# Attention output left unnormalised, its inverse row sums applied to token blocks in the FFN

## The chip, the cores and the metric

The kernel runs on one core of a Trainium2 chip. The metric is the device time of one execution in microseconds (us), lower is better. The time shown for a kernel is the median of its runs.

## What is computed

Three layers are chained, all in f32:

1. Sparse attention: 4 batches, 8 heads, 576 positions, 64 per head. `scores = q k^T / 8`; a score under its row's maximum minus `tau` is dropped; the rest goes through `exp(score - max)`; each row is divided by its sum plus 1e-9 and multiplied by `v`.
2. An FFN on 2304 tokens of 512: `h = x w_in` (2048 wide), `g = h - tanh(h)`, `y = g w_out`.
3. A mixture of 8 experts, top 1: each token goes to the expert with its largest logit, through `relu(x w1) w2` (1024 wide), and is scaled by two gate values.

## The kernel before

The program writes out the instruction stream of each engine by hand, with semaphores between them; nothing reorders it. It has three stages.

**Attention** runs in 8 iterations (`ITERS`). One iteration holds two pairs of heads, `s` = 0 and 1; a pair is two heads side by side in the 128 partitions. An iteration has 9 groups (`GROUPS`), of two query tiles of 128 rows each (`a` = 0, 1): groups 0 to 3 are pair 0, group 4 (`NK`) takes the 64 remaining rows of both heads of both pairs, groups 5 to 8 are pair 1. Matmuls use f32 operands split in a rounded high part and a low part (`khi`, `klo`, and q high and low stacked in `qst`).

- TensorE (`group`, L677) does in this order: scores of tile 0 of group g (L611; 4 matmuls, 8 in group 4, in each tile), the 4 transposes of tile 0 of group g-1 (L624), scores of tile 1, the products with v of group g-2 (L648), the 4 transposes of tile 1 of g-1, then the shared tail transpose and the broadcast of the inverse sums into PSUM (`transposes_tail`, L634: L639, L642, L645). The score tiles are two PSUM buffers, one for each `a`: scores of group g wait for the mask of the same `a` in group g-1 (L614).
- VectorE (`group`, L1064): row maximum of tile 0 (L1021), sum plus epsilon of the group before (L1037), threshold 0 (L1026), reciprocal (L1042), row maximum 1, threshold 1, mask 0 (L1032), normalising the output of group g-2 (L1054, L1060), mask 1. A threshold is one `scalar_tensor_tensor` on 128x2 that makes both the mask's limit and the bias of the exponential.
- ScalarE: two exponentials (L891, scale 1/8 in the instruction), then copies of the transposed tiles from PSUM (L900, L903).
- GpSimd: for each pair it issues the loads of the rounded q and k (L384, L386) once the pair's buffers are free of TensorE's reads (L383), waits for the data, subtracts to get the low part of q (four instructions, L395) and of k (four, L402), and after pair 1 splits two pieces of `w_in` (L430). It also issues the loads of `w_in` and `w_out` (L421).
- SyncE: loads of the raw q and k, of v and `w_in`, and the stores of the attention output to DRAM (`stores`, L296).

**FFN**: 6 blocks of 384 tokens, 16 steps `f` each. In a step TensorE does `hidden` (L709, 12 matmuls) and, two steps behind, `down` (L741, 9 matmuls); ScalarE the tanh (L925), VectorE three operations (`gelu_free`, L1106). The tokens of a block are loaded twice, as f32 by SyncE and rounded by GpSimd (`load_x`, L264), and GpSimd subtracts the two (`split_x`, L486). In block 0, VectorE also splits `w_out` (`split_wout`, L1100), whose pieces SyncE loads from L320 on.

**Experts**: tiles of 128 routed rows, not touched by the change, except that some scratch tiles of the routing table lie elsewhere.

Of the kernel before, what the change touches and what calls it, by code (L numbers as in the profile page):

```python
# [27 lines left out]
def build(nc, qk, v_main, v_tail, tau, w_in, w_out, w_gates, w_experts, out):  # L28
# [9 lines left out]
    P = 128  # L38
# [42 lines left out]
    x_dram = nc.dram_tensor("x_t", [BATCHES, PER_BATCH, P, SEQ], f32, kind="Internal").ap()  # L81
    routed = nc.dram_tensor("routed", [E * REGION, ROW], f32, kind="Internal").ap()

    with ExitStack() as whole:
# [20 lines left out]
        table = sb("table", [1, 256], i32)  # L105

# [18 lines left out]
        probt = [sb1(f"probt{r}", [P, 2, NK * P]) for r in range(3)]  # L125
        tailt = [sb1(f"tailt{r}", [P, 3 * P]) for r in range(3)]
        xpair = [sb1(f"xpair{s}", [P, SEQ]) for s in range(2)]
        win_raw = [sb1(f"win_raw{s}", [P, WCH]) for s in range(2)]
        tau_sb = sb1("tau_sb", [P, 1])
        cmul, cadd = sb1("cmul", [P, 2]), sb1("cadd", [P, 2])  # L130
        rowmax_sb, thr = sb1("rowmax_sb", [P, 2]), sb1("thr", [P, 2, 2])
        rowsum, rowsum_eps = sb1("rowsum", [P, 2, 2]), sb1("rowsum_eps", [P, 2])
        rinv = sb1("rinv", [P, 2])
# [30 lines left out]
        t_cmp, s_cmp, s_sel = sb2("t_cmp", [1, E, TOKENS // P]), sb2("s_cmp", [1, SLOTS, E]), sb2("s_sel", [1, SLOTS, E])  # L164
        l_cmp, l_sel = sb2("l_cmp", [1, SLOTS, E - 2]), sb2("l_sel", [1, SLOTS, E - 2])
        s_load, s_exp, s_before, s_row, s_tmp = (sb2(n, [1, SLOTS]) for n in ("s_load", "s_exp", "s_before", "s_row", "s_tmp"))
# [22 lines left out]
        pt = [psum[:, 4 + a, :] for a in range(2)]  # L189
        tl, ot = psum[:, 6, :], psum[:, 7, :]  # L190
# [13 lines left out]
        eps_ready, rinv_ready = sem("eps_ready"), sem("rinv_ready")  # L204
        transposed, copied, pv_ready, norm_ready, x_stored = sem("transposed"), sem("copied"), sem("pv_ready"), sem("norm_ready"), sems("x_stored", 2)
        phase1_done = sem("phase1_done")
        x_loaded, xhi_loaded, x_split = sems("x_loaded", 2), sems("xhi_loaded", 2), sem("x_split")
# [54 lines left out]
        LAST_OF_PAIR = (NK, GROUPS - 1)  # L262

        def load_x(engine, into, k, loaded):  # L264

            for n in range(2):
                t = k % 3 * TB + n * (TB // 2)
                engine.dma_start(into[:, :, n * (TB // 2):(n + 1) * (TB // 2)],
                                 x_dram[k // 3 * 2 + t // SEQ].rearrange("c p n -> p c n")[:, :, t % SEQ:t % SEQ + TB // 2]).then_inc(loaded, 16)
# [3 lines left out]
        def _(sp):  # L273
# [13 lines left out]
            sp.dma_start(tau_sb[:, :], tau.to_broadcast([P, 1])).then_inc(tau_loaded, 16)  # L287
# [8 lines left out]
            def stores(it, more):  # L296
# [6 lines left out]
                for s in range(2):  # L303
                    done = GROUPS * it + LAST_OF_PAIR[s] + 1
                    if more:
                        sp.wait_ge(pv_ready, done)
                        load_v(s, 2 * it + 2 + s)
                    sp.wait_ge(norm_ready, done)
                    sp.dma_start(x_pairs[2 * it + s], xpair[s][:, :]).then_inc(x_stored[s], 16)

            x_pairs = x_dram.rearrange("b c p n -> (b c) p n")
# [5 lines left out]
            load_x(sp, x_lo[0].bitcast(f32), 0, x_loaded[0])  # L317
# [1019 lines left out]
```

## Time and profile before

| | us |
|---|---|
| median of 3 runs | 1089.21 (1087.46 to 1091.64) |
| the profiled execution | 1092.08 |
| its span, first to last instruction | 1090.5 |
| TensorE busy | 1024.0 (94%) |
| VectorE busy | 553.1 (51%) |
| GpSimd busy | 402.6 (37%) |
| ScalarE busy | 333.8 (31%) |

The rows further down come from the profile of that execution. Times are counted from the start of its span. A share of the whole span mixes three stages, so a row is read with the stage that it belongs to: attention up to about 330 us, the FFN up to about 725, the experts after that. A busy time of TensorE counts from a matmul's issue to its modelled end; matmuls overlap, so the distance between starts tells the pace.

### The profile page before, as it was taken

To read this page: it belongs to the slowest core of one execution; us is meant where nothing else is said; L and a number is where in the kernel's file an instruction comes from. 1 tells how busy PE (TensorE), PEld (TensorE's weight loads), DVE (VectorE), ACT (ScalarE), POOL (GpSimd) and SP (SyncE) were. 2 spreads that over 40 slices of the span, in tenths; PEclk is the share of its full clock that TensorE was granted. 3 is DMA by queue.
4 is the path that set the end of the run, shared out by engine and by line. 5 is a ranking of instruction groups with operands and counts; after the bars stand their busy time and mean duration, and the time that the engine had idled before them with its cause. 6 is when DMAs were issued, how large, how long until landed. Compare 5 with 4: busy or idle time off the path is not lost.

```text
span 1090.5 us, 21877 instructions
## 1 busy us (share of the span) xinstructions
PE 1024.0 (94%) x6809; PEld 879.8 (81%) x6810; DVE 553.1 (51%) x1423; ACT 333.8 (31%) x621; POOL 402.6 (37%) x410
## 2 busy tenths in 40 slices
PE   3999999999999999999999999998399999999894
PEld 3788888888888989989898898997288888888783
DVE  3899999999985543434334434343323222232221
ACT  2666666666661111121111111212022222222120
POOL 5546354454622010120200301004576665757540
PEclk9999999999999999999999999999599999999998
DMA  7675656567425250030300300005698778787510
GB/s 220 188 239 150 204 177 208 163 200 222 147 51 147 68 145 1 21 67 1 87 0 0 87 0 29 1 1 200 204 412 308 250 240 275 247 263 241 192 69 19
DMA packets 60929, 156.53 MB, mean 144 GB/s; under 512 B 10590, under 2 KB 22878, under 8 KB 56800
## 3 DMA queue, kind: packets, MB, share of 16 engines
q1 hardware_dynamic: 34688, 74.51, 22.0%
q0 software_dynamic: 23184, 76.05, 21.6%
q10 hardware_dynamic: 3024, 5.53, 1.6%
q8 instruction: 21, 0.34, 0.1%
q14 instruction: 12, 0.10, 0.0%
HBM read 139.78 MB, written 17.59 MB: 144 GB/s over the span
## 4 chain that ended last, share of the span: by engine, by line
PE 75%; DVE 12%; DMA 5%; issue 3%; POOL 1%; POOLq 1%; ACT 0%; SPq 0%; DVEq 0%
PE psum L718 18%; PE psum L726 17%; PE psum L860 10%; PE psum L840 9%; PE psum L620 7%; PE psum L667 5%; DVE rowmax_sb L1021 4%; DVE prob L1032 4%; PE psum L631 4%; DMA w_sb<-w_experts 2%; PE psum L645 1%; PE psum L771 1%; PE psum L850 1%; DVE thr L1026 1%; DMA out<-y_out,y_tok 1%
## 5 line engine op out<-in xcount | busy, mean ns | idle before, releaser
L543 POOL TENSOR_TENSOR w_sb<-w_raw,w_sb 128x1024 f32 (+1 forms) x64 | 150.8, 2386 | 90.7 <-DMA w_sb<-w_experts 90.7
L1110 DVE TENSOR_TENSOR g<-psum,tanh 128x384 f32<-128x384 f32 x96 | 53.4, 557 | 231.3 <-ACT tanh L925 231.2
L891 ACT ACTIVATE prob<-psum,thr 128x576 f32<-128x576 f32 x144 | 106.8, 742 | 127.2 <-DVE thr L1026 127.2
L925 ACT ACTIVATE tanh<-psum 128x384 f32<-128x384 f32 x96 | 47.2, 492 | 292.4 <-PE psum L718 292.4
L718 PE MATMUL psum<-x_hi,win_hi 128*128 128x384 f32 x384 | 132.5, 345 | 1.3 <-DVE g L1110 1.3
L718 PE MATMUL psum<-x_hi,win_lo 128*128 128x384 f32 x384 | 129.2, 336 | 0.0
L718 PE MATMUL psum<-x_lo,win_hi 128*128 128x384 f32 x384 | 128.9, 336 | 0.0
L620 PE MATMUL psum<-klo,qst 128*128 128x288 f32 x320 | 104.8, 344 | 25.3 <-POOLq L462 15.7
L519 POOL DMA_INDIRECT routed<-rows,slot x18 | 19.2, 1066 | 294.4 <-DVE slot L1180 290.8
L840 PE MATMUL psum<-w_sb,xt_hi 128*128 x368 | 119.3, 405 | 2.8 <-DVE xt_lo L1256 2.3
L860 PE MATMUL psum<-w_sb,ht_hi 128*128 x368 | 116.6, 398 | 4.5 <-DVE ht_lo L1262 4.0
L1021 DVE TENSOR_REDUCE rowmax_sb<-psum 128x1 f32<-128x576 f32 x144 | 108.7, 755 | 23.7 <-PE psum L620 23.7
L1032 DVE SCALAR_TENSOR_TENSOR prob<-psum,thr,prob 128x576 f32<-128x576 f32 x144 | 116.5, 809 | 0.4
L726 PE MATMUL psum<-wout_hi,g_lo 128*128 128x512 f32 x288 | 114.0, 396 | 0.0
L726 PE MATMUL psum<-wout_lo,g_hi 128*128 128x512 f32 x288 | 113.6, 394 | 0.0
L726 PE MATMUL psum<-wout_hi,g_hi 128*128 128x512 f32 x288 | 112.6, 391 | 0.9 <-DVE g_lo L1115 0.6
L620 PEld LDWEIGHTS psum<-klo,qst 128*128 128x128 f32 x320 | 61.7, 193 | 40.1 <-DVE prob L1032 17.8
L631 PE MATMUL psum<-ident,prob 128*128 128x128 f32 x576 | 91.6, 282 | 0.3 <-ACT probt L900 0.3
L620 PE MATMUL psum<-khi,qst 128*128 128x288 f32 x320 | 90.9, 300 | 0.0
L840 PEld LDWEIGHTS psum<-w_sb,xt_hi 128*128 128x128 f32 x368 | 68.6, 191 | 18.7 <-issue 3.7
L860 PEld LDWEIGHTS psum<-w_sb,ht_hi 128*128 128x128 f32 x368 | 68.2, 190 | 18.5 <-issue 5.2
L667 PE MATMUL psum<-probt,vm 128*64 128x128 f32 (+1 forms) x1280 | 80.6, 269 | 0.5 <-ACT tailt L903 0.5
(149 smaller groups left out, 1806.5 us busy)
## 6 DMA issues: line engine op xcount, KB each, us to landing
w_raw<-w_experts SPq DMA_DIRECT2D x64, 512.0 KB, 4.8
w_sb<-w_experts POOLq DMA_DIRECT2D x32, 1024.0 KB, 9.4
raw<-qk SPq DMA_DIRECT2D x16, 640.0 KB, 5.1
khi<-qk POOLq DMA_DIRECT2D x16, 640.0 KB, 5.3
qst<-qk POOLq DMA_DIRECT2D x16, 576.0 KB, 4.4
xr<-routed ACTq DMA_DIRECT2D x21, 257.0 KB, 5.2
raw<-qk SPq DMA_DIRECT2D x16, 288.0 KB, 4.2
x_t<-xpair SPq DMA_DIRECT2D x16, 288.0 KB, 2.2
```

Source lines behind the costliest of these rows:

```text
L543: pool.tensor_tensor(w_sb[:, columns(o + EW, CH)], raw_part[:, n * CH:n * CH + CH], w_sb[:, columns(o, CH)], ALU.subtract).then_inc(wlo_re ...
L620: last = pe.matmul(score[a][:, half, :], q_stationary(s, h, t), k[:, h, o:o + HALF], start=j == 0, stop=j == len(terms) - 1)
L631: last = pe.transpose(pt[a][:, k * P:k * P + P], prob[g % 3][:, o + k * P:o + k * P + P], ident[:, :])
L667: last = pe.matmul(ot[a * HD:a * HD + HD, out_at:out_at + width], st, mv, start=k == 0, stop=k == NK)
L718: last = pe.matmul(hps[f % 2], w[:, o:o + P], x[:, c, :], start=c == 0 and n == 0, stop=c == DC - 1 and n == 2)
L726: last = pe.matmul(yps[j], g[f % 4][:, t], w[:, f * D:f * D + D], start=f == 0 and n == 0, stop=f == FC - 1 and n == 2)
L840: last = pe.matmul(h3[b], x[:, c * P:c * P + P], w_sb[:, bass.ds(o + lo, BANK)], start=c == 0 and n == 0, stop=c == DC - 1 and n == 2)
L860: last = pe.matmul(y3, h[:, f * P:f * P + P], w_sb[:, bass.ds(o + lo, D)], start=f == 0 and n == 0, stop=f == EC - 1 and n == 2)
L891: act.activation(two(prob[g % 3][:, a * SEQ:a * SEQ + SEQ]), score[a], ACT.Exp, bias=thr[:, a, 1:2], scale=SCALE).then_inc(exp_ready, 1)
L1021: dve.tensor_reduce(rowmax_sb[:, a:a + 1], score[a], AX.XY, ALU.max).then_inc(max_ready, 1)
L1032: dve.scalar_tensor_tensor(tile, score[a], thr[:, a, 0:1], tile, ALU.is_ge, ALU.mult, accum_out=rowsum[:, a, 0:1]).then_inc(prob_ready, 1)
L1110: dve.tensor_tensor(g_sb[f % 2][:, :], hps[f % 2], tanh_sb[f % 2][:, :], ALU.subtract).then_inc(g_ready, 1)
```

## The change

- q is multiplied by 1/8 once it is split: by GpSimd, one `tensor_scalar` over 128x1152 for each pair (for the first pair by ScalarE and VectorE). GpSimd's four subtractions on q become one instruction over 64x1152.
- VectorE keeps the negated row maxima, with `tau` beside them; they are the bias of the exponentials directly. One `tensor_reduce` makes both thresholds of a group. Epsilon, reciprocal and normalising leave the group.
- Row sums of all tiles are kept in columns. Once per iteration, epsilon is added (in group 1 of the next iteration), TensorE transposes the sums behind the scores of tile 0 of group 2, VectorE takes the reciprocal, and SyncE stores it to DRAM in four DMAs, after a wait for it.
- TensorE's group is scores 0, scores 1, transposes (4, then 5 with the tail), products with v. The broadcast of the inverses is gone.
- ScalarE copies two units per group (512 and 640 columns) and also the unnormalised output (L1054 and L1060 are gone).
- In the FFN a block's tokens and their inverses (one row broadcast to 64 partitions) are loaded by SyncE in 6 DMAs. VectorE multiplies, ScalarE rounds, VectorE subtracts, in steps 3 to 12 of the block before; for block 0 GpSimd does it. GpSimd's `split_x` is gone.
- SyncE loads the first pieces of `w_out` behind the last stores of inverses.

```diff
+        inverse_dram = nc.dram_tensor("inverse", [BATCHES, PER_BATCH, 2, SEQ], f32, kind="Internal").ap()
...
-        def load_x(engine, into, k, loaded):
+        SUMS_AT = (2, 0)
+        X_PARTS = 6
+        def load_x(engine, k):
+            s = k % 2
             for n in range(2):
...
+                engine.dma_start(x_lo[s].bitcast(f32)[:, :, into],
+                                 x_dram[batch].rearrange("c p n -> p c n")[:, :, at]).then_inc(x_loaded[s], 16)
+                for a in range(2):
+                    engine.dma_start(x_hi[s].bitcast(f32)[a * HD:a * HD + HD, :, into],
+                                     inverse_dram[batch, :, a, at].unsqueeze(0).to_broadcast([HD, DC, TB // 2])).then_inc(x_loaded[s], 16)
+        X_SCALE, X_HIGH, X_LOW = (3, 5, 7, 11), (3, 5, 7, 11), (4, 6, 9, 12)
...
         # SyncE, stores(it, more)
-                    sp.wait_ge(norm_ready, done)
+                    sp.wait_ge(out_copied, done)
                     sp.dma_start(x_pairs[2 * it + s], xpair[s][:, :]).then_inc(x_stored[s], 16)
+                sp.wait_ge(rinv_ready, it + 1)
+                for s in range(2):
+                    o = s * 2 * (NK + 1)
+                    sp.dma_start(inverses[2 * it + s][:, 0:NK * P].rearrange("a (g n) -> g a n", n=P), rinv[o:o + 2 * NK, :]).then_inc(rinv_stored, 16)
+                    sp.dma_start(inverses[2 * it + s][:, NK * P:SEQ], rinv[2 * NK + s:2 * NK + s + 1, :].rearrange("p (a n) -> p a n", a=2)).then_inc(rinv_stored, 16)
...
             stores(ITERS - 1, False)
-            sp.wait_ge(norm_ready, GROUPS * ITERS)
-            for f in range(2):
-                sp.dma_start(wout_raw[f], w_out[:, f * D:f * D + D]).then_inc(woutraw_loaded[f], 16)
             sp.wait_ge(qklo_ready[0], 2 * ITERS)
             sp.wait_ge(qklo_ready[1], 2 * ITERS)
             sp.wait_ge(winlo_ready, 2 * ITERS)
+            for f in range(2):
+                sp.dma_start(wout_raw[f], w_out[:, f * D:f * D + D]).then_inc(woutraw_loaded[f], 16)
...
         # GpSimd, split_q
-                for a in range(2):
-                    for o in (0, HALF):
-                        q_low = qst[s][HD:P, a * KW + o:a * KW + o + HALF]
-                        last = pool.tensor_tensor(q_low, raw[s][HD:P, a * SEQ + o:a * SEQ + o + HALF], q_low, ALU.subtract)
-                last.then_inc(qklo_ready[s], 1)
+                q_low = qst[s][HD:P, :].rearrange("p (a n) -> p a n", a=2)[:, :, 0:SEQ]
+                pool.tensor_tensor(q_low, raw[s][HD:P, 0:2 * SEQ].rearrange("p (a n) -> p a n", a=2), q_low, ALU.subtract).then_inc(qlow_ready, 1)
+                pool.wait_ge(step_const, PHASE1_CONST)
+                pool.wait_ge(qlow_ready, 2 * it + s)
+                q = qst[s][:, :].rearrange("p (a n) -> p a n", a=2)[:, :, 0:SEQ]
+                pool.tensor_scalar(q, q, SCALE, None, ALU.mult).then_inc(qklo_ready[s], 1)
...
         # TensorE
+                if (g, a) == SUMS_AT and not isinstance(it, int):
+                    pe.wait_ge(eps_ready, it)
+                    last = pe.transpose(turned_sums, sum_eps[:, :], ident[:, :])
                 last.then_inc(scores_ready, 1)
...
                 scores(it, g, 0)
+                scores(it, g, 1)
                 if g >= 1 or not start:
                     transposes(*before(it, g, 1), 0)
-                scores(it, g, 1)
+                    transposes(*before(it, g, 1), 1)
                 if g >= 2 or not start:
                     times_v(*before(it, g, 2))
-                if g >= 1 or not start:
-                    transposes(*before(it, g, 1), 1)
-                if g >= 1 or not start:
-                    transposes_tail(*before(it, g, 1))
...
         # ScalarE
-                act.wait_ge(thr_ready, n + 1)
-                wait(act, transposed, 3 * (GROUPS * it + g - 2))
+                act.wait_ge(max_ready, n + 1)
+                wait(act, transposed, 2 * (GROUPS * it + g - 2))
                 act.activation(two(prob[g % 3][:, a * SEQ:a * SEQ + SEQ]), score[a], ACT.Exp,
-                               bias=thr[:, a, 1:2], scale=SCALE).then_inc(exp_ready, 1)
+                               bias=negmax[:, a, 0:1]).then_inc(exp_ready, 1)
...
+            act.wait_ge(qkhi_loaded[0], 32)
+            first_q = qst[0][:, :].rearrange("p (a n) -> p a n", a=2)[:, :, 0:SEQ]
+            act.activation(first_q, first_q, ACT.Copy, scale=SCALE).then_inc(q_scaled, 1)
...
         # VectorE
-                dve.tensor_reduce(rowmax_sb[:, a:a + 1], score[a], AX.XY, ALU.max).then_inc(max_ready, 1)
+                dve.tensor_reduce(negmax[:, a, 0:1], score[a], AX.XY, ALU.max, negate=True).then_inc(max_ready, 1)
...
+            def threshold(it, g):
+                dve.wait_ge(max_ready, TILES * it + 2 * g + 2)
+                dve.tensor_reduce(thr[:, :], negmax[:, :, :], AX.X, ALU.add, negate=True).then_inc(thr_ready, 1)
...
+            def add_eps(it):
+                dve.wait_ge(prob_ready, TILES * it + TILES)
+                dve.tensor_scalar(sum_eps[:, 0:TILES], rowsum[:, columns(TILES * it, TILES)], EPS, None, ALU.add).then_inc(eps_ready, 1)
+            def inverses(it):
+                wait(dve, rinv_stored, 64 * it)
+                dve.reciprocal(rinv[0:TILES, :], turned_sums[0:TILES, :]).then_inc(rinv_ready, 1)
...
+                if g == 1 and not start:
+                    add_eps(it - 1)
+                if (g, 0) == SUMS_AT and not start:
+                    dve.wait_ge(scores_ready, scores_seen(it, g, 0))
+                    inverses(it - 1)
                 row_max(it, g, 0)
-                if old:
-                    sum_eps(*before(it, g, 1))
-                threshold(it, g, 0)
-                if old:
-                    inverse(*before(it, g, 1))
                 row_max(it, g, 1)
-                threshold(it, g, 1)
+                threshold(it, g)
                 mask(it, g, 0)
-                if g >= 2 or not start:
-                    normalise(*before(it, g, 2))
                 mask(it, g, 1)
...
+            def x_scale(k, s, c, loaded):
+                dve.wait_ge(x_loaded[s], 16 * X_PARTS * loaded)
+                dve.wait_ge(x_split, DC * k + c - 1)
+                dve.tensor_tensor(x_sb[c % 2][:, :], x_lo[s].bitcast(f32)[:, c, :], x_hi[s].bitcast(f32)[:, c, :], ALU.mult).then_inc(x_scaled, 1)
+            def x_low(k, s, c):
+                dve.wait_ge(xhi_ready, DC * k + c + 1)
+                dve.tensor_tensor(x_lo[s][:, c, :], x_sb[c % 2][:, :], x_hi[s][:, c, :], ALU.subtract).then_inc(x_split, 1)
```

## Rows read from the trace of the kernel before

**Rows 1.** Busy us by stretch: length, PE, PEld, DVE, ACT, POOL, clock, DMA.
```profile
20.00:300.00 280.00, 272.44 (x2831) 227.85 (x2832) 259.24 (x736) 177.75 (x324) 144.77 (x202) 1.00 0.62 191
340.00:700.00 360.00, 359.39 (x1889) 324.78 (x1888) 147.72 (x352) 57.93 (x117) 42.11 (x46) 1.00 0.16 43
```
**Rows 2.** Chain that ended last, 164 to 182 us: start, us, what.
```profile
164.41 0.84 DVE prob L1032 x2
...
165.29 0.80 PE psum L620 x4
...
172.40 0.73 PE psum L620 x4
...
173.56 0.53 PE psum L620 x4
...
176.03 0.37 PE psum L645 x4
176.40 0.74 PE psum L620 x4
...
178.26 0.77 DVE rowmax_sb L1021
...
179.74 0.75 DVE prob L1032 x2
```
**Rows 3.** Timeline of GpSimd, one iteration of attention: start, us, instruction, [idle before].
```profile
190.73 0.73 POOL L384 DMA_DIRECT2D qst<-qk  x1 [4.81 <-PE psum L620]
...
196.74 3.08 POOL L395 TENSOR_TENSOR qst<-raw,qst 64x288 fp32r<-64x288 f32 x4 [4.72 <-DMA khi<-qk]
...
208.77 0.70 POOL L384 DMA_DIRECT2D qst<-qk  x1 [4.49 <-PE psum L620]
...
221.39 2.81 POOL L430 TENSOR_TENSOR win_lo<-win_raw,win_hi 128x256 f32 x4
229.03 0.73 POOL L384 DMA_DIRECT2D qst<-qk  x1 [4.83 <-PE psum L620]
```
**Rows 4.** Lines L1026 and L1037 by themselves: duration in ns, min/median/max.
```profile
L1026 DVE SCALAR_TENSOR_TENSOR thr<-cmul,rowmax_sb,cadd x144: 220/222/916, 17.9 to 323.6; 128x2 f32<-128x2 f32 x144
...
L1037 DVE TENSOR_REDUCE rowsum_eps<-rowsum x72: 145/147/157, 21.9 to 325.5; 128x2 f32<-128x4 f32 x72
```
**Rows 5.** Groups by line, 0 to 305 us: busy us, mean ns, idle before.
```profile
L891 ACT ACTIVATE prob<-psum,thr 128x576 f32<-128x576 f32 x134 | 99.4, 742 | 119.5 <-DVE thr L1026 119.5
...
L402 POOL TENSOR_TENSOR klo<-raw,khi 128x320 fp32r<-128x320 f32 x60 | 50.3, 870 | 1.2
```
**Rows 6.** Timeline of the start, 0 to 17 us.
```profile
3.00 0.56 POOL L436 MEMSET pad_rows<- 128x514 f32 x1
...
10.84 1.49 DVE L1083 TENSOR_TENSOR klo<-raw,khi 128x1280 fp32r<-128x1280 f32 x1 [10.84 <-DMA khi<-qk]
...
15.33 0.23 POOL L460 TENSOR_SCALAR cadd<-tau_sb 128x1 f32<-128x1 f32 x1
...
15.67 0.61 PE L620 MATMUL psum<-klo,qst 128*128 128x288 f32 x1 [15.67 <-POOLq L462]
```
**Rows 7.** Timeline of TensorE at the passage from attention to FFN.
```profile
329.92 0.44 PE L718 MATMUL psum<-x_hi,win_hi 128*128 128x384 f32 x1
...
335.64 0.44 PE L718 MATMUL psum<-x_hi,win_hi 128*128 128x384 f32 x1 [1.28 <-DVE g L1110]
```
**Rows 8.** SyncE's token loads for block 2; landing times in the FFN.
```profile
392.47 0.93 SPq L268 DMA_DIRECT2D x_lo<-x_t  x2
...
DMA to landing us min/median/max: 3.5/4.2/4.9
```
**Rows 9.** Timeline of the FFN's block 1: VectorE's casts, and GpSimd's split.
```profile
402.59 1.17 DVE L1113 CAST g_hi<-g 128x384 fp32r<-128x384 f32 x1
...
404.94 0.36 DVE L1113 CAST g_hi<-g 128x384 fp32r<-128x384 f32 x1
...
399.62 3.92 POOL L493 TENSOR_TENSOR x_lo<-x_lo,x_hi 128x384 fp32r<-128x384 f32 x4 [5.36 <-DMA x_hi<-x_t]
```

More of the change, by code:

```diff
@@ L105, in build @@
         table = sb("table", [1, 256], i32)
+        x_sb = [sb(f"x_sb{n}", [P, TB]) for n in range(2)]
         both = whole.enter_context(ExitStack())
@@ L188, in build @@
         score = [psum[:, 2 * a:2 * a + 2, 0:HALF] for a in range(2)]
-        pt = [psum[:, 4 + a, :] for a in range(2)]
-        tl, ot = psum[:, 6, :], psum[:, 7, :]
+        pt_all, ot = psum[:, 4:7, :].rearrange("p b n -> p (b n)"), psum[:, 7, :]
+        UNIT = (slice(0, NK * P), slice(NK * P, 2 * SEQ))
+        turned_sums = psum[:, 0, BANK - P:BANK]
+        assert HALF <= BANK - P and SCALE == 2.0 ** -3
         hps = [psum[:, b, 0:TB] for b in range(2)]
@@ L286, in _ @@
             load_qk(0, 0)
-            sp.dma_start(tau_sb[:, :], tau.to_broadcast([P, 1])).then_inc(tau_loaded, 16)
+            for a in range(2):
+                sp.dma_start(negmax[:, a, 1:2], tau.to_broadcast([P, 1])).then_inc(tau_loaded, 16)
             sp.wait_ge(qkhi_loaded[0], 32)
@@ L408, in split_qk @@
                 load_qk_hi(it, s)
-                if s == 1:
+                if s == 1 and not isinstance(it, int):
                     pool.wait_ge(qklo_ready[0], 2 * it + 2)
@@ L520, in scatter_rows @@
                                             in_=rows[:, j, :], in_offset=None).then_inc(scattered, 16)
-            for k in range(BLOCKS):
-                if k >= 1:
-                    scatter_rows(k - 1)
-                if k + 2 < BLOCKS:
-                    split_x(k + 2)
+            for k in range(BLOCKS - 1):
+                scatter_rows(k)
             def load_hi(e, s, part, pieces=(0, 1)):
@@ L909, in group @@
                     copies(*before(it, g, 1))
+                if g >= 2 or not start:
+                    copy_out(*before(it, g, 2))
+            act.wait_ge(qkhi_loaded[0], 32)
+            first_q = qst[0][:, :].rearrange("p (a n) -> p a n", a=2)[:, :, 0:SEQ]
+            act.activation(first_q, first_q, ACT.Copy, scale=SCALE).then_inc(q_scaled, 1)
             for g in range(GROUPS):
@@ L950, in gate_exponentials, with x_high, tokens_block @@
                 act.activation(zexp[:, :], zsum[:, :], ACT.Exp, scale=-1.0).then_inc(zexp_ready, 1)
-            def tokens_block(k, start):
+            def x_high(k, s, c):
+                act.wait_ge(x_scaled, DC * k + c + 1)
+                act.activation(x_hi[s][:, c, :], x_sb[c % 2][:, :], ACT.Copy).then_inc(xhi_ready, 1)
+            def tokens_block(k, s, start, more=True):
                 for f in range(FC):
                     tanh(k, f)
+                    if more and f in X_HIGH:
+                        x_high(k + 1, 1 - s, X_HIGH.index(f))
                     if not start:
@@ L1031, in mask @@
                 tile = two(prob[g % 3][:, a * SEQ:a * SEQ + SEQ])
-                dve.scalar_tensor_tensor(tile, score[a], thr[:, a, 0:1], tile,
-                                         ALU.is_ge, ALU.mult, accum_out=rowsum[:, a, 0:1]).then_inc(prob_ready, 1)
-            def sum_eps(it, g):
-                dve.wait_ge(prob_ready, TILES * it + 2 * g + 2)
-                dve.tensor_reduce(rowsum_eps[:, :], rowsum[:, :, :], AX.X, ALU.add).then_inc(eps_ready, 1)
-            def inverse(it, g):
-                dve.wait_ge(eps_ready, GROUPS * it + g + 1)
-                wait(dve, transposed, 3 * (GROUPS * it + g))
-                dve.reciprocal(rinv[:, :], rowsum_eps[:, :]).then_inc(rinv_ready, 1)
@@ L1064, in group @@
-            def group(it, g, start):
-                old = g >= 1 or not start
-                row_max(it, g, 0)
-                if old:
-                    sum_eps(*before(it, g, 1))
-                threshold(it, g, 0)
-                if old:
-                    inverse(*before(it, g, 1))
+                dve.scalar_tensor_tensor(tile, score[a], thr[:, a:a + 1], tile,
+                                         ALU.is_ge, ALU.mult, accum_out=rowsum[:, columns(n, 1)]).then_inc(prob_ready, 1)
@@ L1186, in tokens_block @@
                     gelu_free(k, f)
+                    if next_loaded is not None and f in X_SCALE:
+                        x_scale(k + 1, 1 - s, X_SCALE.index(f), next_loaded)
+                    if next_loaded is not None and f in X_LOW:
+                        x_low(k + 1, 1 - s, X_LOW.index(f))
                     if not start:
```

211 lines of the change are left out of this document (98 added, 113 removed).

## The prediction

> **What bounds the kernel now.** I read the busy time by stretch first [rows 1]. In attention TensorE is busy 272 of 280 us and VectorE 259: two engines near their limit. In the FFN TensorE is busy 359.4 of 360 us and VectorE 148, so work added there to VectorE and ScalarE has room. The granted clock is 1.00 in both. Then the chain that ended last, inside attention [rows 2]. It has two kinds of group. In one, the chain stays on TensorE, and the scores of the next group start exactly 4.00 us later (172.40 to 176.40): TensorE is the bound. In the other it crosses VectorE, as after 178.26, where a threshold holds the masks up. Across one iteration it comes to 38.3 us, from one load of pair 0 to the next on GpSimd (190.73 to 229.03) [rows 3], that is 4.25 a group, of which TensorE's own work explains 4.00 and a little more for group 4.
>
> Why the second kind exists is in the durations of single lines [rows 4]: a threshold takes 0.22 us but up to 0.92, while the `tensor_reduce` of the same 128x2 size stays between 0.145 and 0.157. Below, the same is seen to happen to a cast while GpSimd works.
>
> **TensorE's group.** The broadcast of the inverses goes: 0.37 us of the 4.00 [rows 2]. The other matmuls stay, in another order. A score block costs 0.73 after products and 0.53 after transposes, so a switch can cost 0.2; one switch of six goes. So a group costs 3.43 to 3.63 us; I take 3.63, since both score blocks now wait for masks.
>
> **The loop through VectorE.** Scores 1 of a group need mask 1 of the group before. Then: 0.04 to start, scores 0.80, row maximum 0.77 [rows 2], threshold as a reduce 0.15 [rows 4] with 0.04 for the semaphore before the scores, the maximum, the threshold and mask 0, mask 0 at 0.75 and mask 1 at 0.84 [rows 2]. Sum 0.80 + 0.77 + 0.15 + 0.75 + 0.84 + 0.15 = 3.46 us. The exponential of tile 1 takes 0.74 [rows 5] and runs beside threshold and mask 0 (0.98), so it does not lengthen this. VectorE loses sum, one threshold, reciprocal and normalising; ScalarE gains a copy of 128 columns and has 119 us of idle time at L891 to put it in [rows 5]. So the loop is just inside TensorE's 3.63, and what is late next on these two engines is TensorE itself.
>
> **An iteration by TensorE:** 9 x 3.63, plus the 8 more score matmuls of group 4 at 0.53/4 each, 1.06, plus about 0.3 (an estimate from one transpose and one wait, bounds 0.1 to 0.6) for transposing the sums and their reciprocal: 34.0 us.
>
> **GpSimd's loop.** One iteration has 4.49 + 4.83 us of waiting for TensorE to free the buffers [rows 3], so GpSimd needs 38.3 - 9.3 = 29.0. The change adds one scale of 128x1152 for each pair. No row has one. Low bound: a fill of 128x514 at 0.56 us, the same rate for 1152 columns, 1.26 us [rows 6]; the one `tensor_scalar` there, on one column, is 0.23, so a fixed cost is inside that. High bound: the two-input subtraction, 0.87 us for 320 columns [rows 5], so 3.13. I take 1.3, since it has one input and is nearer the fill. The four subtractions on q in one instruction cost the same 3.1. Loop: 31.6 us. Further, loads of pair 1 are issued in the old trace 4.5 us after those of `w_in` and `w_out`; when GpSimd no longer waits they stand right behind them in the same queue. That costs between 0 and those 4.5 us; I take 2. So 33.6 us, 0.4 under TensorE's 34.0: two loops nearly tie, and I take 34.0 for the iteration.
>
> **Queues moved past.** SyncE now waits for the reciprocals, which come in group 2 of the next iteration, ahead of the raw loads of q and k for the iteration after that. These are late by some 8 us, and GpSimd needs them only in the second half of the iteration: hidden. Without that cover it would be GpSimd's wait that grew.
>
> **The start.** TensorE's first matmul waits for GpSimd until 15.67 us [rows 6]. Now ScalarE scales q (two exponentials' worth of columns, 1.48 us by the exponential's row [rows 5]) beside VectorE's 1.49 on k from 10.84, and VectorE then takes 1152/1280 of 1.49, 1.34. First matmul at 13.7, a gain of 2.0. GpSimd also issues pair 1's loads at about 6 us, before pair 0's have landed; at worst that gives the 2.0 back.
>
> **The passage to the FFN.** Before, from the first matmul at 15.67 to the FFN's first at 329.92 [rows 7], 314.25 = 8 x 38.3 + 7.85, the rest being a slow first iteration and the drain. The drain loses two broadcasts of 0.37 and gains a transpose: 7.2. Then block 0: hidden step 2 waited 1.28 us for the first piece of `w_out` [rows 7]; four DMAs of inverses now stand ahead of it on SyncE, at 0.93/2 each [rows 8]: 1.9 more. Block 0's tokens are prepared on GpSimd after its last split: some 10 us (the subtractions alone are 3.92 [rows 9], a multiply the same, a copy half) plus 2.8 for `w_in`, against four groups and the drain, about 20: hidden. If GpSimd ran late, it would show at the first FFN matmul.
>
> **FFN blocks.** Loads: six DMAs at 0.46 and 4.9 to land [rows 8], 7.7 us, against 10.1 us from the issue at 392.47 to the first cast of the next block at 402.59 [rows 9], and the data is used three steps later. VectorE gains eight operations per block of some 0.6 us, and is idle for 59% of this stretch [rows 1]. Nothing.
>
> **Sum.** 13.7 + 8 x 34.0 + 7.2 = 292.9 against 329.92: 37.0 less; minus 1.9: 35.1. The profiled execution took 1092.08, so 1057.0; the median of the runs is 2.9 lower, so **1054 us**.
>
> **The rivals.**
>
> *GpSimd becomes the bound* (0.20). With the scale at 3.13 us its loop is 29.0 + 6.3 + 2 = 37.3, 3.3 x 8 = 26 us more: 1080; at 2.1 it is 35.2: 1064. For it: the tie above. Against: one input, not two.
>
> *VectorE's epsilon waits for GpSimd* (0.10). A cast took 1.17 us at 402.59 against 0.36 at 404.94; GpSimd's split ran from 399.62 to 403.54 [rows 9]. So an operation from SBUF to SBUF with one input was held too. Epsilon is such an operation, once per iteration, and GpSimd's subtraction on q is now 3.1 us in one piece. Epsilon comes about 6.4 us after the last scores of group 8 (3.63 - 0.73 - 0.53 = 2.4 of group 8, 3.63 of group 0, and a bit); the subtraction starts 6.0 after the load's issue [rows 3], later if the loads are. A full hit costs 7 x 3 = 21 us: 1075. Against: it needs GpSimd to be prompt, and the tie says that it is not. The Trainium skill, page "SBUF — State Buffer", section "SBUF: two separate sides", has the rule: VectorE and GpSimd share a port pair, and whichever starts first keeps it for its whole instruction. The held cast and the thresholds agree with it; by it alone the sum would be 1075, and the longer instruction speaks against the change.
>
> *Faster* (0.15). TensorE at 3.43 and no late loads: 9 x 3.43 + 1.36 = 32.2, 8 x 1.8 = 14 less: 1040.
>
> *The group does not shorten* (0.04). If both score blocks at the head of the group leave TensorE waiting some 0.5 us for mask 1, the group is 4.1 again, 8 x 9 x 0.47 = 34 more: 1088, no change.
>
> *Slower* (0.04). The scale on GpSimd is dearer than any row. It decides from an iteration of 34.0 + 35.1/8 = 38.4, so a scale of (38.4 - 31)/2 = 3.7 us. At twice the two-input price, 6.3, the loop is 43.6 and the time 1131. Against: no row of GpSimd's arithmetic is dearer per column than 2.7 ns.
>
> **How the numbers follow.** The forecast, with about 6 us either way, has 0.47. Its neighbours reach from 1040 to 1080, so the range is 1038 to 1076, which leaves out the two last rivals and the top of the first. A measurement of this kernel can tell about 0.5%, 5.4 us, from no change: faster 0.92, within 0.04, slower 0.04.
>
> **What would show it.** Right: score blocks 3.6 us apart with the chain on TensorE; first matmul near 13.7; FFN's first matmul near 293; GpSimd's scale near 1.3 us with little waiting for TensorE left; the FFN still 99% busy; a stall of about 3 us at hidden step 2. Wrong: TensorE waiting at a group's head for `qst` (GpSimd), epsilon longer than 1 us, or casts in the FFN waiting for token loads.

## The result, and the profile after

The changed kernel takes **1113.41 us** (1109.30 to 1115.31, 4 runs) against 1090.43 (1087.46 to 1091.65, 4 runs) of the kernel before: a ratio of 1.021, 95% interval 1.0173 to 1.0247. It is slower: the interval leaves out no change, though it reaches to both sides of 2%. The forecast was 1054, with a range to 1076: wrong in sign.

The profiled execution took 1113.85, so 56.9 more than the 1057.0 that the sum gave for a profiled one. TensorE's own records split this: first score matmul 15.03 (forecast 13.7), then an iteration each 40.8 us (mean of seven, 39.6 to 41.7; forecast 34.0), so the first FFN matmul comes at 341.45 in place of 292.9: +48.6. The FFN takes 437.9 against 426.5 before (forecast 428.4): +9.5. The rest is 1.2 shorter.

Busy time by stretch, kernel after (columns as in [rows 1]):

```profile
20.00:300.00 280.00, 245.00 (x2475) 218.64 (x2474) 202.44 (x446) 167.16 (x316) 171.34 (x158) 0.93 0.55 176
340.00:700.00 360.00, 350.73 (x1834) 317.07 (x1835) 157.88 (x385) 65.20 (x133) 13.43 (x18) 0.99 0.17 49
```

In attention TensorE fell from 272 to 245 of 280 us and VectorE from 259 to 202: neither is the bound any more. GpSimd rose from 145 to 171, and the granted clock fell from 1.00 to 0.93. In the FFN TensorE now has 9 us of holes.

GpSimd's timeline, one iteration, kernel after (answers to [rows 3]):

```profile
117.94 0.78 POOL L410 DMA_DIRECT2D qst<-qk  x1
118.72 0.56 POOL L412 DMA_DIRECT2D khi<-qk  x1
128.84 2.66 POOL L419 TENSOR_TENSOR qst<-raw,qst 64x1152 fp32r<-64x1152 f32 x1 [9.56 <-DMA khi<-qk]
131.67 3.12 POOL L423 TENSOR_SCALAR qst<-qst 128x1152 fp32r<-128x1152 f32 x1 [0.17 <-POOL qst L419]
134.78 3.29 POOL L429 TENSOR_TENSOR klo<-raw,khi 128x320 fp32r<-128x320 f32 x4
138.03 0.59 POOL L447 DMA_DIRECT2D win_hi<-w_in  x1
138.62 0.54 POOL L447 DMA_DIRECT2D wout_hi<-w_out  x1
139.15 0.73 POOL L410 DMA_DIRECT2D qst<-qk  x1
139.86 0.57 POOL L412 DMA_DIRECT2D khi<-qk  x1
147.43 2.65 POOL L419 TENSOR_TENSOR qst<-raw,qst 64x1152 fp32r<-64x1152 f32 x1 [7.00 <-DMA khi<-qk]
150.25 3.12 POOL L423 TENSOR_SCALAR qst<-qst 128x1152 fp32r<-128x1152 f32 x1 [0.18 <-POOL qst L419]
...
159.42 0.78 POOL L410 DMA_DIRECT2D qst<-qk  x1
```

The waits for TensorE ahead of the loads (4.81, 4.49, 4.83 in [rows 3]) are gone: no load has an idle time in front of it, so GpSimd is the bound. Two things fill its loop: the scale, 3.12 us each, and the waits for the loads themselves, 9.56 and 7.00 where the old trace had 4.72 [rows 3] for pair 0 and 4.90 for pair 1. SyncE's timeline, kernel after, shows what is under way beside pair 0's load at 117.94, and further down the end of its work for attention (`rows<-w_out` is the load of the first pieces of `w_out`, under the buffer's other name):

```profile
116.79 0.33 SPq L302 DMA_DIRECT2D win_raw<-w_in  x1
117.33 0.53 SPq L293 DMA_DIRECT2D raw<-qk  x1
118.06 0.44 SPq L294 DMA_DIRECT2D raw<-qk  x1
118.68 0.33 SPq L302 DMA_DIRECT2D win_raw<-w_in  x1
...
342.26 0.69 SPq L332 DMA_DIRECT2D inverse<-rinv  x1
...
345.09 0.82 SPq L350 DMA_DIRECT2D rows<-w_out  x2
```

TensorE's timeline, kernel after, at its three kinds of stop (once in an iteration, at hidden step 2 of block 0, between blocks 2 and 3):

```profile
138.31 0.60 PE L630 MATMUL psum<-klo,qst 128*128 128x288 f32 x1 [4.87 <-POOL klo L429]
...
349.27 0.69 PE L714 MATMUL psum<-x_hi,win_hi 128*128 128x384 f32 x1 [3.37 <-DVE g L1122]
...
563.46 0.68 PE L714 MATMUL psum<-x_hi,win_hi 128*128 128x384 f32 x1 [5.19 <-issue]
```

From within each of these stops on, the granted clock stands at 0.50, the lower level of 1.2 GHz, for 3.4 or 6.8 us. Windows of the kernel after, one ahead of the first of these stops and one around its end:

```profile
104.00:136.30 32.30, 28.72 (x318) 25.33 (x316) 25.76 (x57) 21.48 (x41) 20.43 (x16) 1.00 0.49 155
136.40:143.10 6.70, 4.79 (x23) 4.45 (x25) 3.06 (x6) 2.42 (x4) 4.03 (x7) 0.50 0.61 182
```

In attention this costs little, since GpSimd, the bound there, waits for TensorE nowhere; in the FFN, where TensorE is the bound, it adds to the stop.

### The profile page after: what moved, and what is told of

The parts are those of the page before. It is cut to its first block, busy times and chain, and to the rows that moved or that the text cites. A ratio compares the mean times of both kernels' runs of the same rounds, so it can differ in the third digit from the quotient of the medians.

```text
span 1112.3 us, 21108 instructions
## 1 busy us (share of the span) xinstructions
PE 1009.5 (91%) x6545; PEld 883.9 (79%) x6546; DVE 514.6 (46%) x1168; ACT 342.1 (31%) x650; POOL 412.5 (37%) x348
## 4 chain that ended last, share of the span: by engine, by line
PE 60%; DMA 16%; POOL 11%; issue 7%; DVE 2%; POOLq 1%; SPq 1%; ACT 0%; DVEq 0%
PE psum L714 18%; PE psum L722 17%; DMA khi<-qk 10%; PE psum L856 8%; PE psum L836 8%; POOL klo L429 4%; POOL qst L419 3%; DMA w_sb<-w_experts 3%; PE psum L630 2%; PE psum L663 2%; PE psum L767 1%; PE psum L644 1%; PE psum L846 1%; POOL win_lo L456 1%; PE psum L759 1%
## 5 line engine op out<-in xcount | busy, mean ns | idle before, releaser
L887 ACT ACTIVATE prob<-psum,negmax 128x576 f32<-128x576 f32 x144 | 103.3, 741 | 125.2 <-DVE negmax L1045 124.2
L1045 DVE TENSOR_REDUCE negmax<-psum 128x1 f32<-128x576 f32 x144 | 104.5, 751 | 72.4 <-PE psum L630 71.7
L630 PEld LDWEIGHTS psum<-klo,qst 128*128 128x128 f32 x320 | 64.8, 202 | 71.1 <-issue 49.6
L1062 DVE SCALAR_TENSOR_TENSOR prob<-psum,thr,prob 128x576 f32<-128x576 f32 x144 | 112.0, 815 | 10.1 <-ACT prob L887 1.6
L630 PE MATMUL psum<-khi,qst 128*128 128x288 f32 x320 | 94.4, 311 | 0.0
L419 POOL TENSOR_TENSOR qst<-raw,qst 64x1152 fp32r<-64x1152 f32 x15 | 39.7, 2645 | 123.8 <-DMA khi<-qk 111.2
L896 ACT ACTIVATE probt<-psum 128x512 f32<-128x512 f32 (+1 forms) x144 | 85.4, 648 | 0.2
L663 PE MATMUL psum<-probt,vm 128*64 128x128 f32 (+1 forms) x1280 | 83.1, 274 | 0.5 <-ACT xpair L907 0.5
```

Of the source, the lines that this page charges most:

```text
L630: last = pe.matmul(score[a][:, half, :], q_stationary(s, h, t), k[:, h, o:o + HALF], start=j == 0, stop=j == len(terms) - 1)
L663: last = pe.matmul(ot[a * HD:a * HD + HD, out_at:out_at + width], st, probt[r][:, o:o + width], start=k == 0, stop=k == NK)
L887: act.activation(two(prob[g % 3][:, a * SEQ:a * SEQ + SEQ]), score[a], ACT.Exp, bias=negmax[:, a, 0:1]).then_inc(exp_ready, 1)
L896: act.activation(probt[g % 3][:, UNIT[u]], pt_all[:, UNIT[u]], ACT.Copy).then_inc(copied, 1)
L1045: dve.tensor_reduce(negmax[:, a, 0:1], score[a], AX.XY, ALU.max, negate=True).then_inc(max_ready, 1)
L1062: dve.scalar_tensor_tensor(tile, score[a], thr[:, a:a + 1], tile, ALU.is_ge, ALU.mult, accum_out=rowsum[:, columns(n, 1)]).then_inc(prob_r ...
```

## The experiments

Two theories of the attention part: **the scale** at 3.12 us is too dear for GpSimd, or **the loads** push into each other now that GpSimd issues them without a pause. The next three tell what the scale is worth and what it takes.

**1. Without the scale.** The multiply by 1/8 of all pairs but the first is left out.

```diff
-                pool.tensor_scalar(q, q, SCALE, None, ALU.mult).then_inc(qklo_ready[s], 1)
+                pool.sem_inc(qklo_ready[s], 1)
```

> The changed kernel with GpSimd's multiplication by 1/8 left out (scores of all pairs but the first are 8 times as large, so other scores are dropped and other experts are chosen; only attention is read, its iteration was 41.4 us). Theory A, the scale's price: GpSimd is the bound, and 2 x 3.12 us go from its loop, so the iteration is 35.2 us if the loads of q and k wait as long as now (9.6 and 7.0 us), down to 33 us, TensorE's own, if they wait less. Theory B, the transfers are the bound: the waiting for loads grows into the freed time and the iteration stays over 39 us.

1076.65 (one run, 1089.63 before). An iteration is 34.4 us (35.2 the first) and the first FFN matmul comes at 294.91: with the scale gone, TensorE's loop is close to the 34.0 that was forecast. The time itself is not compared: the scores differ, so TensorE has 1152 matmuls with expert weights in place of 1104, and the part behind the FFN takes 342.2 us against 332.6 in the changed kernel. But the waits for loads stay: 8.1 to 9.1 us (pair 0) and 6.7 to 7.4 (pair 1).

**2. The old kernel with the scale alone** (times 1.0, at the same place).

```diff
+                pool.tensor_scalar(q, q, 1.0, None, ALU.mult).then_inc(qklo_ready[s], 1)
```

> The kernel before with a GpSimd multiplication of q by 1.0, 128x1152, behind each split of q but the first, 3.1 us each. Theory A: its GpSimd waited 9.3 us per iteration for TensorE, and 6.2 us fit into that; the iteration stays at 38.3 to 39.3 us and the time within 10 us of before. Theory B: shorter waits push the loads of q and k into the others, their waiting grows from 4.7 us towards 7 to 9.6, GpSimd becomes the bound: iteration 41 to 45 us, 20 to 55 us slower than before.

1120.97 (1116.40 to 1125.32, 4 runs), ratio 1.0281 (1.0233 to 1.0329). By durations alone the old loop had room: 29.0 + 6.2 = 35.2, against 38.3 [rows 3]. Yet an iteration took 41.0 to 44.8 us, and the waits for loads rose to 7.1 to 9.4 us (pair 0) and 6.8 to 7.2 (pair 1). Of the pause ahead of pair 0's loads 0 to 2.0 us were left. So the price of the scale is not the whole of it: the waits for loads grow when the pause shrinks.

**3. The changed kernel with the scale on ScalarE**, behind groups 2 and 7.

```diff
-                pool.tensor_scalar(q, q, SCALE, None, ALU.mult).then_inc(qklo_ready[s], 1)
+                act.activation(q, q, ACT.Copy, scale=SCALE).then_inc(qklo_ready[s], 1)
```

> The changed kernel with the multiplication by 1/8 on ScalarE (about 1.3 us per pair, after groups 2 and 7) in place of GpSimd; the result is the same. Theory A: iteration 33 to 35.2 us as with the scale left out, attention 50 to 65 us shorter than the change's, total 1050 to 1065 us. Theory B: iteration over 39 us, total above 1095. A third case: ScalarE, waiting in order for GpSimd's split, holds up exponentials, iteration 36 to 38.

1067.54 (1065.07 to 1073.47, 4 runs), ratio 0.9799 (0.9751 to 0.9847): the rest of the change is a gain. An iteration is 34.4, the clock in attention 1.00, the first FFN matmul at 294.49. The FFN still takes 437.4: its loss is not attention's.

**4. `w_in` and `w_out` loaded behind pair 1's loads**, the scale still on GpSimd.

```diff
                 load_qk_hi(it, s)
+                if w_too:
+                    load_w_hi(it)
...
-                load_w_hi(it)
-                split_qk(it, 1)
+                split_qk(it, 1, True)
```

> The changed kernel with the loads of w_in and w_out issued behind pair 1's loads of q and k instead of ahead of them; the scale stays on GpSimd. If pair 1's 7.0 us of waiting come from standing behind those two loads (1 MB), it falls to about 5 us and the iteration by about 2 us, to 39.4, total about 16 us less than the change's. If it comes from SyncE's loads, nothing changes (within 0.5 us per iteration).

1094.72 (one run). Pair 1's wait, counted from the end of the issue of its own loads (GpSimd issues `w_in` and `w_out` in the first 1.1 us of it), falls from 7.0 us to between 4.7 and 5.2 (6.3 in the first). Pair 0's stays at 7.8 to 10.1, and an iteration is 36.6 to 39.0 after the first.

**5. A copy in place of the scale**: the price that the forecast took, tried by itself. The copy leaves the scaling out.

```diff
-                pool.tensor_scalar(q, q, SCALE, None, ALU.mult).then_inc(qklo_ready[s], 1)
+                pool.tensor_copy(q, q).then_inc(qklo_ready[s], 1)
```

> The changed kernel with GpSimd's multiply of q by 1/8 turned into a copy in place over the same 128x1152 (the scaling of all pairs but the first is left out). Theory G (the price is the operation's: an arithmetic operation takes 2.7 ns a column and a copy 1.3, as the 0.50 us of a 128x384 copy): the copy takes 1.5 us, an iteration 37 to 38.5 us (41.3 minus 2 x 1.6), the time 1083 to 1092: even at nearly the price that the forecast took, GpSimd would have stayed the bound, because of the waits for data. Theory H (the price is that of this shape, in place with gaps between heads): the copy takes about 3.1 us, an iteration 41, the time 1110 to 1115.

1090.00 (one run; 1090.02 before). The line by itself, in this kernel:

```profile
L423 POOL CAST qst<-qst x15: 1134/1136/1148, 21.7 to 282.5; 128x1152 fp32r<-128x1152 f32 x15
```

1.14 us for the same shape, in place: so the 3.12 belong to the arithmetic operation, not to the shape. But an iteration is still 35.5 to 37.8 us, and pair 0 waits 8.3 to 9.9. The 1090.00 can't be held against the old kernel's time: as in experiment 1 there are 1152 matmuls with expert weights, and the part behind the FFN takes 340.9 us. The first matmul behind the FFN comes at 747.54 here, at 756.64 in the old kernel and at 779.62 in the changed one. So even with the scale at less than the 1.3 us that was taken for it, the change would have gained some 9 us of the 35.1 that were forecast.

**6. The loads kept apart**, the scale at 3.12 us still on GpSimd: experiment 4, and SyncE's raw loads of pair 1 and its `w_in` moved behind the store of pair 0's output.

```diff
-                for s in range(2):
-                    if more:
-                        sp.wait_ge(qklo_ready[s], 2 * it + 2)
-                        load_qk(s, 2 * it + 2 + s)
-                        sp.wait_ge(winlo_ready, 2 * it + s + 1)
-                        load_win(s, 2 * it + 2 + s)
+                if more:
+                    sp.wait_ge(qklo_ready[0], 2 * it + 2)
+                    load_qk(0, 2 * it + 2)
...
                     sp.dma_start(x_pairs[2 * it + s], xpair[s][:, :]).then_inc(x_stored[s], 16)
+                    if more and s == 0:
+                        sp.wait_ge(qklo_ready[1], 2 * it + 2)
+                        load_qk(1, 2 * it + 3)
+                        for n in range(2):
+                            sp.wait_ge(winlo_ready, 2 * it + n + 1)
+                            load_win(n, 2 * it + 2 + n)
```

> The changed kernel, its 3.12 us scale still on GpSimd, with w_in and w_out loaded behind pair 1's loads (that alone gave an iteration of 37.5 us) and SyncE's raw loads of pair 1 and both pieces of w_in moved behind the store of pair 0's output, away from GpSimd's loads of pair 0. Theory I (pair 0's wait of 8 to 9.6 us comes from SyncE's loads issued at the same moment): pair 0's wait falls to 5 to 6 us, GpSimd's loop to 34 to 35.5 us, an iteration to 34.4 to 35.5, the time to 1068 to 1079, so the scale at 3.12 us would by itself have cost next to nothing. Theory J (that wait has another cause, or the loads collide at the new place): pair 0's wait stays over 7.5 us, an iteration at 37 to 38.5, the time 1090 to 1100.

1068.80 (one run; 1089.25 before). GpSimd's timeline of this kernel:

```profile
140.38 0.78 POOL L413 DMA_DIRECT2D qst<-qk  x1
...
146.30 2.64 POOL L422 TENSOR_TENSOR qst<-raw,qst 64x1152 fp32r<-64x1152 f32 x1 [4.58 <-DMA khi<-qk]
149.12 3.12 POOL L426 TENSOR_SCALAR qst<-qst 128x1152 fp32r<-128x1152 f32 x1 [0.17 <-POOL qst L422]
...
155.52 0.78 POOL L413 DMA_DIRECT2D qst<-qk  x1
156.30 0.56 POOL L415 DMA_DIRECT2D khi<-qk  x1
156.85 0.55 POOL L452 DMA_DIRECT2D win_hi<-w_in  x1
157.37 0.56 POOL L452 DMA_DIRECT2D wout_hi<-w_out  x1
161.97 2.65 POOL L422 TENSOR_TENSOR qst<-raw,qst 64x1152 fp32r<-64x1152 f32 x1 [4.04 <-DMA khi<-qk]
...
173.97 0.78 POOL L413 DMA_DIRECT2D qst<-qk  x1
```

The scale is as dear as ever, the waits are 4.58 and 4.04 (5.11, counted as in experiment 4), and GpSimd's loop is 33.6 us here (33.6 to 34.8 in all). The iteration is 34.4 from the third on. Only the order of DMAs differs from the slow kernel, and from experiment 4 only SyncE's order: so it is SyncE's loads of pair 1 and `w_in` that made pair 0 wait. Which of them was not tried.

**7. The same with the stores of inverses behind the next raw loads of pair 0.**

```diff
                     load_qk(0, 2 * it + 2)
+                if not (isinstance(it, int) and it == 0):
+                    store_inverses(it - 1)
...
+            def store_inverses(it):
                 sp.wait_ge(rinv_ready, it + 1)
```

> The same with the four stores of inverses behind the raw loads of pair 0 of the next iteration, so that these loads are some 3 us further from GpSimd's loads of pair 0. Theory I: pair 0's wait at 4.7 to 5.3 us, an iteration 34.4 to 35, the time 1066 to 1075. Theory J: no difference from the kernel without this step.

1073.02 (1067.91 to 1074.01, 4 runs), ratio 0.9832 (0.9790 to 0.9874). Pair 0 waits 4.6 to 5.0 us and an iteration is 34.4 to 34.6 from the third on, as without this step. The order of experiment 6, with this step, is thus measured as a gain too, and the place of the inverses is not what mattered.

The next five are for the FFN, all with the scale on ScalarE.

**8. Token loads one step later**: is the stop between blocks 2 and 3 made by the token loads beside it?

```diff
-                sp.wait_ge(h_ready, FC * (k - 1))
+                sp.wait_ge(h_ready, FC * (k - 1) + 1)
```

> ScalarE's scale as in e3_act_scale, and SyncE issues a block's token loads one step later (after the first hidden step of the next block). In e3_act_scale TensorE stood still for 4.8 us at the start of block 3, where its loop jumps back, while instruction packets and the token loads were on the DMA engines. Theory C, the instructions are fetched again at the jump and stand behind the token loads: the stall falls to under 2.5 us, FFN 3 to 6 us shorter. Theory D, the fetch takes that long by itself: the stall stays at 4.5 to 5.5 us, FFN unchanged.

1068.74 (one run); the stop is 3.29 us (511.73 to 515.01) against 4.80 without the step. Partly: the loads lengthen it and don't make it.

**9. TensorE's FFN loop written out.** The chain shows the stop as "issue", and it lies where TensorE's loop jumps back, behind a body of two blocks. The old kernel has the same loop and jumps at the same place.

```diff
-            with pe.Fori(0, (BLOCKS - 1) // 2) as j:
-                tokens_block(2 * j + 1, 1, False)
-                tokens_block(2 * j + 2, 0, False)
-            tokens_block(BLOCKS - 1, 1, False)
+            for k in range(1, BLOCKS):
+                tokens_block(k, k % 2, False)
```

> As e3_act_scale, with TensorE's loop over the FFN's blocks written out, so that there is no jump back; the token loads stay where they were. Theories C and D both: no stall over 1 us at the start of block 3, FFN 5 to 6.5 us shorter (4.8 and the half clock after it). If the stall stays, it is neither, but a wait for the tokens of block 3 or for VectorE.

1065.53 (one run). The chain that ended last, in the same place of this kernel:

```profile
511.77 4.37 PE psum L720 x18
516.14 4.01 PE psum L712 x23
```

No stop; each block after the first takes 71.6 us, and the FFN 431.4, 6.0 less than in experiment 3.

**10. The first pieces of `w_out` ahead of the last inverses.**

```diff
+                if not more:
+                    load_wout()
                 sp.wait_ge(rinv_ready, it + 1)
```

> As e3_act_scale, with the first two loads of w_out issued ahead of the last four stores of inverses. If these four DMAs on SyncE are what lengthened the stall at the third hidden step (3.78 us against 1.62 before), it falls to 1.6 to 2.0 us, the granted clock does not drop after it, and block 0 takes about 69 us in place of 73.8: 4 to 5 us less. If the transfer itself is late for another cause, the stall stays over 3 us.

1070.72 (one run). The stop at step 2 falls to 0.93 us, but a new one of 4.40 starts at 307.65, where the next pieces wait behind the six token loads of block 1; block 0 takes 74.2. What was late next took it back.

**11. All so far**: experiments 3, 4, 9 and 10.

> As e3_act_scale, with the loads of w_in and w_out behind pair 1's, TensorE's FFN loop written out, and w_out ahead of the last inverses. If the three losses are what was left: attention's iteration stays at 34.4 us (TensorE is its bound, GpSimd gets more room), FFN 10 to 11 us shorter than in e3_act_scale, total 1055 to 1058 us. If GpSimd still held TensorE in e3_act_scale, the iteration falls to 33 us and the total to about 1045.

1063.86 (1061.16 to 1066.81, 4 runs), ratio 0.9764 (0.9728 to 0.9801). Iterations 34.3 to 35.1, the FFN 431.9, a stop of 4.46 left in block 0.

**12. The same, with pieces 2 and 3 of `w_out` ahead of block 1's tokens**, which are prepared from step 6.

```diff
-            load_x(sp, 1)
             for f in range(2, FC):
+                if f == 4:
+                    load_x(sp, 1)
...
+        FIRST_HIGH, FIRST_LOW = (6, 8, 10, 12), (7, 9, 11, 13)
```

> The version before it moved the stall in block 0 (4.46 us at hidden step 5) behind the six token loads of block 1; its block 0 took 74.2 us against 71.6 for the others. Here pieces 2 and 3 of w_out go ahead of those loads, and block 0 prepares block 1's tokens from step 6 instead of step 3. Theory E (the stall is a matter of place in SyncE's queue alone): no TensorE gap over 1.5 us in block 0, no half clock there, block 0 at 69 to 71.5 us, the time 3 to 5 us under that version, 1058 to 1061. Theory F (the queue is full at this point, whatever stands first): the stall moves on to piece 4 or 5 or to the tokens and keeps 3 us or more, block 0 stays at 73 to 75 us, the time 1062 to 1066.

**1056.76** (1054.87 to 1059.27, 4 runs) against 1090.02 (1087.95 to 1093.80, 7 runs): ratio 0.9690 (0.9659 to 0.9721), the fastest of all here. Windows of this kernel, and its TensorE at step 2:

```profile
20.00:290.00 270.00, 264.32 (x2826) 235.74 (x2826) 230.50 (x510) 201.22 (x374) 148.67 (x169) 1.00 0.63 200
340.00:700.00 360.00, 359.05 (x1897) 324.47 (x1896) 153.21 (x392) 68.30 (x138) 12.12 (x12) 1.00 0.12 35
```

```profile
300.90 0.45 PE L718 MATMUL psum<-x_hi,win_hi 128*128 128x384 f32 x1 [1.19 <-DVE g L1137]
```

TensorE has 359.05 of 360 us in the FFN, the clock is 1.00 in both stretches, block 0 takes 69.0 and the four behind it 71.6.

## Why the prediction was wrong

**TensorE's group and iteration: nearly right.** In experiment 6 the chain has it (start, us, what):

```profile
190.61 1.31 PE psum L634 x8
...
194.14 1.50 PE psum L634 x8
```

3.53 us from scores to scores here. The seven plain groups of that iteration are 3.49 to 3.70 apart, 3.62 on average against the 3.63 taken; so neither "Faster" (3.43) nor "The group does not shorten" (4.1) happened. The iteration is 34.4 against 34.0. The term that was too small is the one for the sums: "about 0.3 (... bounds 0.1 to 0.6)". The group that transposes them takes 4.46, so 0.8 more, since VectorE's reciprocal stands ahead of its row maxima and TensorE then waits for a mask:

```profile
202.26 0.40 PE L634 MATMUL psum<-klo,qst 128*128 128x288 f32 x1 [0.80 <-DVE prob L1066]
```

The threshold as a reduce and epsilon, lines by themselves in the kernel after:

```profile
L1053 DVE TENSOR_REDUCE thr<-negmax x72: 156/157/159, 18.1 to 335.7; 128x2 f32<-128x4 f32 x72
...
L1068 DVE TENSOR_SCALAR sum_eps<-rowsum x8: 169/172/177, 60.6 to 337.6; 128x18 f32 x7, 128x18 f32<-128x18 f32 x1
```

0.157 against 0.15, and never held. Epsilon was never held either, at most 0.18 us, and no more in the runs in which GpSimd keeps pace (0.18 in experiments 3 and 6): that rival did not happen. It is a matter of when the two meet, and no run here made them meet.

**The scale: mis-sized.** The step is "I take 1.3, since it has one input and is nearer the fill". It measured 3.12, the upper bound (3.13). The number of inputs was the wrong likeness: 3.12 us are 2.7 ns a column as for two inputs, while the copy took 1.14. The Trainium skill, page "GPSIMD Engine Reference", section "4.1 Engine selection", says that operations with one input run at roughly line rate on GpSimd, unlike those with two; for this multiply the trace disagrees (2.7 ns a column, against 1.0 for the copy). The rival "GpSimd becomes the bound" named this price, and gave 1080.

**The loads: the step that turned the sign.** "That costs between 0 and those 4.5 us; I take 2" was right for pair 1: 7.0 (mean) against 4.9 in the old trace, 2.1 more. What the step left out is pair 0. GpSimd's pause ahead of pair 0's load was also the time in which SyncE's raw loads landed; without it both are issued in the same microsecond, and pair 0 waits 8.9 (mean) against 4.9. That is 3.9 more before rounding, for which the prediction put nothing. In a steady iteration of the kernel before, SyncE's loads come some 5 us ahead of the GpSimd load at 229.03 [rows 3]:

```profile
223.51 0.50 SPq L275 DMA_DIRECT2D raw<-qk  x1
224.20 0.44 SPq L276 DMA_DIRECT2D raw<-qk  x1
```

With the scale and these waits GpSimd's loop is 33.6 + 2 x 1.82 for the scale + 3.9 for pair 0 + 0.1 for pair 1, less 0.8 for the one subtraction of 2.65 in place of 3.07, plus 0.4 for two semaphores: 40.8, and 40.9 is what its loads stand apart. A row of the kernel before had shown the longer wait, in the one early iteration in which GpSimd hardly paused (GpSimd, then SyncE, kernel before):

```profile
37.20 0.75 POOL L384 DMA_DIRECT2D qst<-qk  x1 [1.18 <-issue]
37.94 0.56 POOL L386 DMA_DIRECT2D khi<-qk  x1
46.02 2.33 POOL L395 TENSOR_TENSOR qst<-raw,qst 64x288 fp32r<-64x288 f32 x3 [7.52 <-DMA khi<-qk]
...
35.35 0.49 SPq L275 DMA_DIRECT2D raw<-qk  x1
36.02 0.44 SPq L276 DMA_DIRECT2D raw<-qk  x1
```

The prediction put that iteration down as "a slow first iteration" and used the steady ones. Much of the waits is bytes. DMA issues, page of the kernel after (KB each, us to landing):

```profile
raw<-qk SPq DMA_DIRECT2D x16, 640.0 KB, 5.5
khi<-qk POOLq DMA_DIRECT2D x16, 640.0 KB, 8.4
qst<-qk POOLq DMA_DIRECT2D x16, 576.0 KB, 7.3
```

A pair's rounded q and k are 1216 KB; GpSimd waited 4.9 us for them alone, and 2.1 us more behind the 1024 KB of `w_in` and `w_out`. Beside pair 0's load SyncE issues 1440 KB (928 of raw q and k, 512 of `w_in`), and there the wait is 3.9 longer. The Trainium skill, page "DMA: Bandwidth & Descriptors", section "Anatomy of one DMA — SWDGE (gpsimd) path", gives 2.0 us plus the bytes at 436 GB/s; by that rule 1216 KB take an estimated 4.9 us and 1024 KB more another 2.4. The trace agrees within about 1 us: counted from the start of the first issue, the load alone takes 6.0 (190.73 to 196.74 [rows 3]), and the 1024 KB add 2.1.

Experiments 1, 5 and 6 put the two terms side by side. Removing the scale alone, or keeping the loads apart alone, brings the iteration back to 34.4; cutting the scale to a third (the copy) is not enough, at 36.6 on average. The scale at 3.12 with loads apart just fits, at 33.6 to 34.8 against TensorE's 34.4.

**The rival "slower"** had the engine right and the mechanism wrong: it needed a scale over 3.7 us, and the scale stayed under that.

**The start**: 15.03 against 13.7, within the bound that was named ("gives the 2.0 back"); that GpSimd's early loads of pair 1 are the cause was not tried.

**The passage**: "four DMAs of inverses ... 1.9 more" was right. The stop at step 2 grew from 1.62 to 3.71 between starts, so 2.1. What was put at nothing is the clock: it was at 0.50 for 6.8 us from within that stop, and block 0 took 73.7 against 69.1: 4.6. Experiments 10 and 12 show that the queue is the cause, and that moving one load only handed the stop on until the six token loads moved too.

**"FFN blocks ... Nothing"** was wrong for TensorE, though right for the engines it looked at: the tokens made VectorE late nowhere. It did not look at TensorE's jump back, which stands behind block 2 and is taken once. The loop's branch by itself, kernel before, then after (ns, min/median/max; it runs twice, once to jump back and once to leave the loop):

```profile
L798 PEldq COMPARE_BRANCH  x2: 83/152/221, 537.9 to 680.9; - x2
```

```profile
L794 PEldq COMPARE_BRANCH  x2: 82/3164/6247, 554.0 to 703.9; - x2
```

The jump took 0.22 us before and 6.25 after. It cost a stop of 5.58 us between starts, then half clock: blocks 2 and 3 took 76.9 and 72.9 against 71.5, 6.8 together, and with block 0's 4.6 the 11.4 that the FFN grew by. Written out, the loop has no such stop. Queues of the page, kernel after, then experiment 9:

```profile
q8 instruction: 29, 0.48, 0.2%
```

```profile
q8 instruction: 26, 0.43, 0.2%
```

Beside the stop two fetches of 16 KB on this queue stand at 557.6 and 561.0, among the token loads; the old kernel has none from 523.3 to 689.7, though it jumps back in that time. The Trainium skill, page "Runtime: NRT & Kernel Launch", section "Instruction fetch mechanics", says that a taken branch whose target is outside the code that is held must wait for a DMA of it; the changed kernel's trace agrees. Why the old kernel's jump needs no fetch stays open. The loop has two blocks of 378 matmuls in both kernels, and in its source only one wait differs, so its length is not the reason. What else the change did, to the place of the loop in the program or to ScalarE's and VectorE's loops (two blocks each since the change, one before), was not tried; in experiment 9 those two loops are as in the changed kernel, and the stop is gone.

## What to carry to other kernels

Before you take work into an engine's idle time, ask what else uses that time: here a pause of 4.8 us kept two engines' loads apart, and an early iteration with a short pause already showed the price. Cost a slack engine's new work by the dearer of the rows when the loop it must fit is within a few per cent of the bound, and lay out the transfers for the case without slack. Look for a loop's jump back in the trace as for a wait, even where the change leaves the loop as it is.

## What the runs showed of the hardware

- On GpSimd a multiply by a constant took 3.12 us and a copy of the same 128x1152, in place, 1.14: nearly a factor of three between two operations with one input.
- In the FFN each stop of TensorE of 3.3 to 5.6 us, between starts, came with 3.4 or 6.8 us at 1.2 GHz, which began within the stop or up to 1.3 us behind it. In the changed kernel's block 0 stop and clock together cost 4.6, where the stop had grown by 2.1. The stop of 1.5 us in experiment 12 came with none, and neither did the old kernel's of 1.6.
- TensorE's jump back over two blocks stopped it for 4.5 to 5.6 us in the kernels made from the change, when token loads ran beside it, and for 3.3 when they ran a step later. In the old kernel the same loop's jump took 0.22 us and stopped it nowhere.
